# A float32 convolution and MLP: the second matrix with activations as the stationary operand, in a phase of its own

### What is the reference?

```python
# x [4, 4096, 192], weight_gen [4, 4096, 8, 7]; w_in [192, 2048], w_out [2048, 192]; all float32
w = softmax(weight_gen, axis=-1)              # over the 7 taps
x_pad = concatenate([zeros(B, 6, D), x], 1)
out = einsum('bshk,bskhg->bshg', w, x_pad[:, idx, :].reshape(B, S, K, H, D // H))
x = out.reshape(16384, 192)
h = x @ w_in
return (h / (1 + exp(-h))) @ w_out
```

### What was edited?

In the second matrix g becomes the stationary operand, 128 units by 128 tokens, and w_out streams: 384 columns (its high and low parts) against `g_high`, and 192 (its high part) against `g_low`. A tile is four groups of 128 tokens of 16 such pairs. The sums of a group lie with tokens on partitions in one bank of a ring of two; ScalarE copies 192 columns of it, VectorE adds the other 192 and writes rows of tokens, with no transposes (the last step of the convolution puts the tokens in the order that this needs). TensorE does all of the first matrix for a tile, then all of the second. `g_high` and `g_low` hold all 16 chunks, the ring of hidden banks grows from 4 to 6, `g_full` keeps 6 chunks, and x is held once, so that the next tile's x is rounded after the first phase. The store of a tile is four transfers, and VectorE's and ScalarE's orders of work are set anew, with their own lists for the first tiles.

```diff
-    H_RING, G_RING = 4, 8
+    H_RING, FULL_RING = 6, 6
+    GROUPS = N // P
+    OUT_RING = 2
...
+    ROUND_FIRST = ("round", "copy", "exp", "copy", "copy", "copy")
...
+    STEADY = {"conv": [0, 0, 1, 0, 0, 1, 0, 0, 1, 0, 0, 0, 0, 0, 0, 0], "act": ROUND_FIRST,
+              "end": ("split", "take") + ("next",) * 4 + ("take",) + ("next",) * 4 + ("take",) + ("next",) * 2 + ("take",)}
...
-        x_high = [sb(f"x_high{b}", [P, 4, N], F32R) for b in range(2)]
-        x_low = [sb(f"x_low{b}", [P, 4, N], F32R) for b in range(2)]
-
-        g_full = sb("g_full", [P, G_RING, N])
-        g_high = sb("g_high", [P, G_RING, N], F32R)
-        g_low = sb("g_low", [P, G_RING, N], F32R)
...
+        x_high = sb("x_high", [P, 4, N], F32R)
+        x_low = sb("x_low", [P, 4, N], F32R)
+
+        g_full = sb("g_full", [P, FULL_RING, N])
+        g_high = sb("g_high", [P, CH, N], F32R)
+        g_low = sb("g_low", [P, CH, N], F32R)
...
-                pe.wait_ge(g_high_ready, unit * CH + (2 * p - 2) if free is None else free)
+                if 2 * p >= H_RING:
+
+                    pe.wait_ge(g_high_ready, unit * CH + (2 * p + 2 - H_RING))
...
-            def sums_main(j, place, n, last_part=True):
-
-                c, (g, gn) = chunk_of(j), place
-                start, stop = j == 0, j == CH - 1
-                for r, rows in enumerate(ROW_HALVES):
-                    nc.tensor.matmul(out_a[r][:, n], w_out_high[rows, c, :], g_high[rows, g, gn], start=start, stop=False)
-                for r, rows in enumerate(ROW_HALVES):
-                    nc.tensor.matmul(out_a[r][:, n], w_out_low[rows, c, :], g_high[rows, g, gn], start=False, stop=False)
-                for r, rows in enumerate(ROW_HALVES):
-                    last = nc.tensor.matmul(out_a[r][:, n], w_out_high[rows, c, :], g_low[rows, g, gn], start=False, stop=stop)
...
+            def first_products(unit, n):
+                for p in range(CHUNK_PAIRS):
+                    high_part(unit, p, n)
+                    low_part(unit, p, n)
+
+            def token_sums(k, j):
+
+                c, tokens = chunk_of(j), slice(k % GROUPS * P, (k % GROUPS + 1) * P)
+                out = out_bank[k % OUT_RING]
+                both = out[:, 0:2 * D].rearrange("p (s d) -> p s d", s=2)
+                if j == 0 and k >= OUT_RING:
+
+                    pe.wait_ge(out_taken, k + 1 - OUT_RING)
+                nc.tensor.matmul(both, g_high[:, j, tokens], w_out[:, :, c, :], start=j == 0, stop=False)
+                done = nc.tensor.matmul(out[:, 0:D], g_low[:, j, tokens], w_out_high[:, c, :], start=False, stop=j == CH - 1)
+                if j == CH - 1:
+                    done.then_inc(sums_ready, 1)
...
+            def second_by_group(unit, groups):
+
+                for k in groups:
+                    for j in range(CH):
+                        if k == groups.start:
+                            pe.wait_ge(g_low_ready, unit * CH + (j + 1))
+                        token_sums(k, j)
...
+            first_products(1, RIGHT)
+            second_by_chunk(1, range(2, GROUPS))
+            for t in range(1, TILES):
+                first_products(t + 1, WHOLE)
+                second_by_group(t + 1, range(t * GROUPS, (t + 1) * GROUPS))
...
+            def copy_part(k):
+
+                act.wait_ge(sums_ready, k + 1)
+                nc.scalar.activation(part[:, k % OUT_RING, :], out_bank[k % OUT_RING][:, D:2 * D], ACT.Copy).then_inc(parts_copied, 1)
...
-            def take_out(t):
-
-                dve.wait_ge(parts_copied, t * 2 + 1)
-                nc.vector.tensor_tensor(sum_a[:, :], out_a[0][:, :], part_a[:, :], ALU.add).then_inc(out_taken, 1)
...
+            def take(k):
+
+                t, g = k // GROUPS, k % GROUPS
+                if g == 0 and t >= 2:
+                    dve.wait_ge(out_stored[t % 2], stored(t % 2, t // 2))
+                dve.wait_ge(parts_copied, k + 1)
+                rows = rows_out[t % 2][:, :, g * DQ:(g + 1) * DQ]
+                by_quarter = [b.rearrange("p (q d) -> p q d", q=Q) for b in (out_bank[k % OUT_RING][:, 0:D], part[:, k % OUT_RING, :])]
+                nc.vector.tensor_tensor(rows, *by_quarter, ALU.add).then_inc(out_taken, 1)
```

More of the change, by code:

```diff
@@ L91, in conv_mlp_program, with order_of, started @@
     TURN_1, SPLIT_1 = 7, 10
[L92 to L99, removed]
+    SHIFT_1 = 14
+    TAKE_1 = 1
+    MAX_AT, SHIFT_AT, TURN_AT = 4, 6, 10
+    LATER = [0] * CH
+    ROUND_FIRST = ("round", "copy", "exp", "copy", "copy", "copy")
+    AT_2 = {"conv": [0, 0, 1, 0, 0, 1, 0, 1, 0, 1, 0, 0, 1, 0, 1, 0], "act": ("copy", "copy", "round", "copy", "exp", "copy"),
+            "end": ("conv",) * 4 + ("take",) + ("conv",) * 3 + ("turn", "split", "shift", "take") + ("next",) * 2 + ("take", "next", "take")}
+    AT_3 = {"conv": [0, 0, 1, 0, 0, 1, 0, 1, 0, 1, 0, 0, 1, 0, 1, 0], "act": ("copy", "round", "copy", "copy", "copy"),
+            "end": ("conv",) * 4 + ("turn", "take", "split", "take") + ("next",) * 4 + ("take", "next", "take")}
+    AT_4 = {"conv": [0, 0, 1, 0, 1, 0, 1, 0, 1, 0, 1, 0, 1, 0, 1, 0], "act": ("copy", "round", "exp", "copy", "copy", "copy"),
+            "end": ("conv", "turn", "take", "split") + ("next",) * 4 + ("take",) + ("next",) * 3 + ("take", "next", "take")}
+    AT_5 = {"conv": [0, 1, 0, 1, 0, 1, 0, 1, 0, 1, 0, 0, 0, 0, 0, 0], "act": ROUND_FIRST,
+            "end": ("split", "take") + ("next",) * 4 + ("take",) + ("next",) * 4 + ("take",) + ("next",) * 2 + ("take",)}
+    STEADY = {"conv": [0, 0, 1, 0, 0, 1, 0, 0, 1, 0, 0, 0, 0, 0, 0, 0], "act": ROUND_FIRST,
+              "end": ("split", "take") + ("next",) * 4 + ("take",) + ("next",) * 4 + ("take",) + ("next",) * 2 + ("take",)}
+    UNITS = TILES + 1
+    def order_of(unit):
+        return {2: AT_2, 3: AT_3, 4: AT_4, 5: AT_5}.get(unit, STEADY)
+    def started(unit):
+        return sum(order_of(unit)["end"].count("next") for _ in range(unit >= 2))
+    assert all(started(u - 1) + sum(order_of(u)["conv"]) + order_of(u)["end"].count("conv") == NCONV for u in range(2, 9))
+    assert NEXT_WIDE + sum(WIDE_AT_1) == 2 * WIDE
     def ops_at(counts, c, start=0):
@@ L214, in conv_mlp_program @@
         x_low_ready = sem("x_low_ready")
[L215 to L218, removed]
+        high_swapped = sem("high_swapped")
+        high_rem_moved = sem("high_rem_moved")
+        low_swapped = sem("low_swapped")
+        low_rem_moved = sem("low_rem_moved")
         first_high_swapped = sem("first_high_swapped")
@@ L286, in low_cols, with stored @@
             return slice(k * LOW_COLS, (k + 1) * LOW_COLS)
+        def stored(half, tiles):
+            return 16 * Q * (tiles + (half == 0))
         block = ctx.enter_context(nc.Block())
@@ L299, in load_x, with store @@
                              ).then_inc(x_loaded[half], 16)
[L301 to L305, removed]
+            def store(t):
+                parts = 2 if t == 0 else 1
+                run = GROUPS // parts * DQ
+                sp.wait_ge(out_taken, (t + 1) * GROUPS)
+                for part_no in range(parts):
+                    for j in range(Q):
+                        col = t * TD + part_no * (TD // 2) + j * run
+                        sp.dma_start(out_lanes[:, col:col + run].rearrange("(q l) d -> l q d", q=Q),
+                                     rows_out[t % 2][j * L:(j + 1) * L, :, part_no * run:(part_no + 1) * run]
+                                     ).then_inc(out_stored[t % 2], 16)
             sp.dma_start(gen[:, 0:FIRST_ITEMS.stop * K], gen_lanes[:, 0:FIRST_ITEMS.stop * K]).then_inc(gen_first_loaded, 16)
@@ L342, in pair @@
[L342 to L363, removed]
+            def moves(unit, n):
+                sp.wait_ge(x_high_ready, 2 * unit - 1)
+                swap(sp, x_high, n, high_swapped)
+                sp.wait_ge(x_high_ready, 2 * unit)
+                move_rem(sp, x_high, n, high_rem_moved)
+                if unit >= EARLY:
+                    sp.wait_ge(x_low_ready, 2 * unit - 1)
+                    swap(sp, x_low, n, low_swapped)
+                    sp.wait_ge(x_low_ready, 2 * unit)
+                    move_rem(sp, x_low, n, low_rem_moved)
@@ new lines, in load_next_gen @@
+            def load_next_gen(pair_no):
+                sp.wait_ge(softmax_steps, (pair_no - 1) * SOFTMAX + 2)
+                load_gen(pair_no)
+            sp.wait_ge(conv_steps, WIDE + 2)
+            load_x(2, 0)
+            load_next_gen(1)
+            moves(1, RIGHT)
+            sp.wait_ge(conv_steps, 3 * WIDE + 2)
+            load_x(3, 1)
+            load_next_gen(2)
+            moves(2, WHOLE)
+            for t in range(1, TILES):
+                store(t - 1)
+                if t + 3 < TILES:
+                    sp.wait_ge(conv_steps, muls_done(t + 1))
+                    load_x(t + 3, (t + 1) % 2)
+                if t % 2 == 1 and (t + 5) // 2 < PAIRS:
+                    load_next_gen((t + 5) // 2)
+                if t + 1 < TILES:
+                    moves(t + 2, WHOLE)
```

(231 more changed lines are left out.)

257 lines of the change are left out of this document (57 added, 200 removed).

### What did one profiled run look like?

One profiled execution on the slowest core, in us unless ns is written; L12 is line 12 of the kernel. 1 busy time (PEld: TensorE's weight loads), 2 busy tenths in 40 slices (PEclk: granted clock), 3 DMA queues, 4 the chain that ended last, 5 costly groups with the idle time before them and its releaser, 6 DMA issues.

```text
span 1137.4 us, 25015 instructions
## 1 busy us (share of the span) xinstructions
PE 1120.5 (99%) x10078; PEld 932.4 (82%) x10078; DVE 907.9 (80%) x1341; ACT 660.8 (58%) x1253; POOL 17.3 (2%) x36
## 2 busy tenths in 40 slices
PE   7999999999999999999999999999999999999997
PEld 6888888888888888888888888888888888888886
DVE  7979878788787877878878788887888788787742
ACT  6656646564565656556565565646656565465553
POOL 4100000000000000000000000000000000000000
PEclk9999999999999999999999999999999999999999
DMA  6302122212122211222211222121222111221010
GB/s 203 76 29 76 59 67 71 79 43 64 44 71 79 71 42 52 57 79 71 70 43 52 65 71 79 52 60 42 68 79 71 47 50 55 79 70 50 17 52 15
DMA packets 34518, 71.61 MB, mean 63 GB/s; under 512 B 6224, under 2 KB 9920, under 8 KB 34432
## 3 DMA queue, kind: packets, MB, share of 16 engines
q1 hardware_dynamic: 32496, 66.21, 19.8%
q0 software_dynamic: 1344, 3.45, 1.1%
q10 hardware_dynamic: 592, 0.60, 0.2%
HBM read 24.10 MB, written 12.58 MB: 32 GB/s over the span
## 4 chain that ended last, share of the span: by engine, by line
PE 94%; DVE 4%; ACT 1%; DMA 1%; ACTq 0%; issue 0%; SPq 0%
PE h_bank L436 15%; PE h_bank L413 15%; PE h_bank L415 15%; PE out_a L450 10%; PE out_a L454 10%; PE out_a L452 10%; PE out_b L465 10%; PE out_b L463 10%; DVE g_low L871 1%; DVE terms L802 1%; DMA x_high<-x_high 1%; DVE terms L832 0%; DVE terms L807 0%; PE h_bank L594 0%; PE h_bank L498 0%; DVE conv L837 0%
## 5 line engine op out<-in xcount | busy, mean ns | idle before, releaser
L626 ACT ACTIVATE g_full<-h_bank 128x512 f32<-128x512 f32 (+1 forms) x512 | 305.3, 596 | 440.6 <-PE h_bank L436 440.6
L871 DVE TENSOR_TENSOR g_low<-g_full,g_high 128x512 fp32r<-128x512 f32 (+1 forms) x512 | 345.5, 676 | 213.3 <-ACT g_high L627 213.1
L627 ACT ACTIVATE g_high<-h_bank 128x512 fp32r<-128x512 f32 (+1 forms) x512 | 306.8, 599 | 0.0
L413 PE MATMUL h_bank<-x_high,w_in_high 64*128 64x512 f32 (+1 forms) x1536 | 296.7, 383 | 2.8 <-DMA x_high<-x_high 2.8
L415 PE MATMUL h_bank<-x_high,w_in_low 64*128 64x512 f32 (+1 forms) x1536 | 296.5, 383 | 0.0
L436 PE MATMUL h_bank<-x_low,w_in_high 64*128 64x512 f32 (+1 forms) x1536 | 213.5, 383 | 0.0
L450 PE MATMUL out_a<-g_high,w_out_high 64*128 64x512 f32 (+1 forms) x1056 | 203.9, 382 | 1.7 <-DVE sum_a L877 0.8
L452 PE MATMUL out_a<-g_high,w_out_low 64*128 64x512 f32 (+1 forms) x1056 | 203.2, 380 | 0.0
L454 PE MATMUL out_a<-g_low,w_out_high 64*128 64x512 f32 (+1 forms) x1056 | 203.2, 380 | 0.0
L463 PE MATMUL out_b<-g_high,w_out_rem 64*128 64x512 f32 (+1 forms) x1056 | 202.7, 380 | 0.0
L465 PE MATMUL out_b<-g_low,w_out_rem 64*128 64x512 f32 (+1 forms) x1056 | 202.7, 380 | 0.0
(11 more groups left out here) (96 smaller groups left out, 499.7 us busy)
## 6 DMA issues: line engine op xcount, KB each, us to landing
x_win<-in_x_lanes SPq DMA_DIRECT2D x31, 528.0 KB, 3.7
x_high<-x_high SPq DMA_DIRECT2D x124, 128.0 KB, 2.9
x_low<-x_low SPq DMA_DIRECT2D x120, 128.0 KB, 3.0
out_lanes<-rows_out SPq DMA_DIRECT2D x32, 384.0 KB, 2.3
gen<-in_gen_lanes SPq DMA_DIRECT2D x15, 224.0 KB, 3.7
w_out_raw<-in_w_out_main POOLq DMA_DIRECT2D x2, 512.0 KB, 5.9
w_in_raw<-in_w_in_main POOLq DMA_DIRECT2D x8, 64.0 KB, 3.1
w_out_rem_raw<-in_w_out_rem POOLq DMA_DIRECT2D x2, 256.0 KB, 6.9
```

The lines of the kernel that those rows point to most:

```text
L413: nc.tensor.matmul(h[r], w_in_high[rows, slot, cols], xh[rows, x_slot, n], start=slot == 0, stop=False)
L626: nc.scalar.activation(g_full[:, c % G_RING, n], h, ACT.Silu)
L627: nc.scalar.activation(g_high[:, c % G_RING, n], h, ACT.Silu).then_inc(g_high_ready, 1)
L871: nc.vector.tensor_tensor(g_low[:, s, n], g_full[:, s, n], g_high[:, s, n].bitcast(F32), ALU.subtract).then_inc(g_low_ready, 1)
```

### How long did it take before?

| what | value |
|---|---|
| median of 3 runs | 1139.47 us (1138.5 to 1139.52) |
| the profiled execution | 1139.33 us, span 1137.4 us, granted clock 0.997 |
| TensorE matmul, busy | 1120.5 us, 99% |
| TensorE weight load, busy | 932.4 us, 82% |
| VectorE, busy | 907.9 us, 80% |
| ScalarE, busy | 660.8 us, 58% |
| chain of waits that ended last | 94% TensorE, 4% VectorE, 1% ScalarE, 1% DMA |

### Faster or slower?

Run time went up by 1.7%.

The changed kernel takes 1158.96 us (median of 4 runs, 1157.49 to 1160.18) against 1139.33 us (median of 4 runs), a ratio of 1.0174 with a 95% interval of 1.0160 to 1.0189. It is slower by 1.7%, clear of the noise though within the 2% that count as the same, where a gain of 3% was forecast. The profiled execution took 1159.54 us, span 1157.7 us.

The account below looks back on a forecast made before the run. TensorE, busy for 99% of the span, was taken to set the pace. From 1139.5 us, 33 came off for the tiles and 2 for the end, and 3 were added for small gaps: about 1107 us, range 1088 to 1138.

Parts of the forecast that it names:

- a pair at 0.267 us: Second matrix, matmuls of 384 and 192 columns at 2.4 GHz: 0.267 us each, 17.1 us for 64, against 18.1 us before.
- the weight load hides behind the 192 columns: Second matrix: the weight load hides behind 192 columns in the earlier kernel's warm-up, so it was expected to hide here.
- the hoped-for gain: Second matrix on TensorE: 1.0 us removed from a tile, 33 us from 32 tiles.
- the 3 us that were allowed for small gaps: Between the two phases: slack of about 1 us is thin, turn and softmax fall late; 3 us added in all.
- What the prediction feared: Every tile: VectorE gives the last g_low 2 us late, or next x late; 31 gaps of 1.5 us, about 1153 us.
- the last g_low: Second phase: ready some 2.9 us after the first phase's last product, needed by the first group only after 15 pairs, 4.0 us.
- The end: End of the kernel: 192 columns to take instead of two full banks and two transposes, saving about 2 us.
- The start: Start of the kernel: expected to stay about even, with no term in the sum.

### Why was the prediction wrong?

In the second matrix the changed kernel runs pairs of full-height matmuls, 384 and 192 columns with a weight load each, where the kernel before ran passes of two half-height matmuls side by side. The prediction costed a pair at 0.267 us, by halving the 0.533 us that the warm-up of the kernel before takes for such a pair at 1.2 GHz, and said that the weight load hides behind the 192 columns. **That step failed, in its reason and in its number, and the price of the pair is the main cause of the outcome.** The pair took 0.2845 us, 64 pairs 18.21 us, so that the second matrix gained nothing on the 80 passes of 18.13 us. That is 36 of the 52 us by which the forecast was too low, and the whole of the hoped-for gain; the loss that is left comes from the changes between the two phases and from the start, below.

The reason: the load does not hide. The load of a 128 by 128 stationary tile takes about 0.11 us, 192 columns 0.080 us, and the rest of the load stands in front of the next 384 columns. With the columns split 288 and 288, as many in all, the load hid, the pair took 0.266 us and the kernel 1123.9 us, 35 us less than with 384 and 192 and faster than the kernel before; with 384 and 128 it took 1161.0 us, no less than with 192.

The warm-up rows already said so, had the loads been read beside the matmuls. Weight loads of the kernel before in the warm-up:

```profile
6.39 0.33 PEld L594 LDWEIGHTS h_bank<-warm 128*128 128x128 f32 x1
6.60 0.33 PEld L595 LDWEIGHTS h_bank<-warm 128*128 128x128 f32 x1
6.92 0.33 PEld L594 LDWEIGHTS h_bank<-warm 128*128 128x128 f32 x1
```

The load that starts with the 192 columns holds the next load back by 0.21 us, and the 384 columns take 0.32 us from there: 0.21 + 0.32 = 0.53 us, which 576 columns at 1.2 GHz, 0.48 us, are not. The 0.16 us between two matmul starts, which the prediction took for a hidden load, is only where the record of the next matmul begins. (The granted clock reads 1.00 in this stretch; that the level is 1.2 GHz is read from 384 columns in 0.32 us, and the pair of 384 and 128 took the same 0.533 us where the granted clock was 0.50.)

The number: halving carried the exposed load over unseen, since half of 0.21 + 0.32 is 0.267. What it missed is some 0.018 us a pair that shows only at full clock. With 384 and 128 columns one and the same trace has both levels: 0.533 us a pair at a granted clock of 0.50 and 0.287 us at 1.00, 0.020 us more than half. Likewise a pass of 512 columns takes 0.2266 us at full clock, 0.013 us more than its columns, but at half clock 0.42 us, no more than its columns (0.427 us). What this time consists of no run shows. That a pair with the load hidden took 0.266 us, about the 0.267 us of the forecast, is a coincidence: it is 0.240 us of columns and twice 0.013 us.

The Trainium skill, "TensorE: Matmul & The Clock Gate", section "LDWEIGHTS (loading the stationary operand)", gives a load as columns over 1.2 GHz, whatever the rows; an estimate by that for 128 columns is 0.107 us. The trace agrees at full clock, 0.11 us, and not in the slow warm-up, where it is 0.21 us.

The second cause is a cost that the prediction did not have: the new phases alternate half-height and full-height matmuls, which the kernel before never did in its steady tiles. A change to half height and back cost 0.38 us where it was added alone (93 half-height passes against 93 full-height matmuls of as many columns, 1211.4 against 1176.4 us). In the changed kernel 0.44 us of a tile lie at its two changes, some 12 us in the 28 steady tiles, against the 3 us that were allowed for small gaps. The Trainium skill, "TensorEngine Tiling (Array Packing)", section "Tiling Modes", says that a change of tiling mode drains TensorE. The trace agrees: around an added half-height pass no load starts for 0.16 and 0.25 us, until the stream before has run out, and the price is the 0.38 us.

What the prediction feared, that ScalarE, VectorE or the next x would come late in each tile, did not happen: in the steady tiles TensorE waits for nobody, and in the tile that starts at 593.74 us the last g_low (VectorE, from 612.50 us, 0.69 us long) was done 2.86 us after the second phase began at 610.33 (2.9 forecast). The end was about right: from the start of the last matmul to the end of the span are 4.67 us instead of 6.38, so 1.7 us were saved and 2 forecast. The start was not even: by the first phase of tile 4 the changed kernel is 7.6 us behind (it starts at 174.18 us; before, that tile's first pass was at 162.02 us with 20 passes of the tile before it still to do, 4.53 us). Timeline of TensorE in the first phase of tile 1 of the kernel after:

```profile
62.52 0.51 PE L432 MATMUL h_bank<-x_high,w_in_high 64*128 64x512 f32 x2 [1.70 <-DMA x_high<-x_high]
...
66.35 0.79 PE L453 MATMUL h_bank<-x_low,w_in_high 64*128 64x512 f32 x2 [0.92 <-DMA x_low<-x_low]
66.95 0.63 PE L432 MATMUL h_bank<-x_high,w_in_high 64*128 64x512 f32 x2
67.37 0.63 PE L434 MATMUL h_bank<-x_high,w_in_low 64*128 64x512 f32 x2
```

TensorE waits for the moved x; then, from 64.0 to 70.8 us, the granted clock is 0.50, and a pass takes 0.42 us, the 1.2 GHz level. Of the 7.6 us, 0.8 had gathered when tile 1 began, and tiles 1, 2 and 3 added 3.7, 2.2 and 0.9. That x is held once and rounded only after the first phase is the likely reason; no run tried it, and the shares of waits and clock were not separated.

The account of the 20.3 us between the two spans: 7.6 us at the start, 28 tiles of 0.514 us (0.08 in the pairs, 0.44 at the changes of phase), 14.4 us, and 1.7 us saved at the end. Against the forecast, which was 52 us too low, it is 36 us from the pair (2048 of 0.2845 instead of 0.267 us), about 9 us from the changes of phase (12 less the 3 allowed) and about 7 us from the start.

### What carries over to other kernels?

Count weight loads beside columns. A matmul that streams for less time than a load lasts leaves the rest of the load in front of the next matmul, so of two unequal streams with a load each the short one is charged as the load. Here 192 columns were too few and 288 were enough; an estimate from the load's 0.11 us at 2.4 GHz puts the border at some 260. The even split took 3% less time, but it left out 48 channels of the result and added a product that the kernel does not want, so it prices the exposed load and is no remedy as it stands. Do not halve a time that was taken at half clock: the pairs here came out 0.018 to 0.020 us above the half. Before a tiled matrix and a full-height one are put in turns, price the change of height (0.38 us there and back) times its number.

### What did the runs show of the hardware?

- The start of a matmul's record is not the start of its stream: the record of the 384 columns began 0.09 us after the start of its weight load, before the 0.11 us of that load were over, and the time showed up before the next matmul.
- The load followed the clock: 0.21 us from load to load in the warm-up, where 384 columns take 0.32 us (1.2 GHz), 0.11 us at 2.4 GHz.
- Streams with a load each took 0.013 us more than their columns at full clock (0.2266 us for a pass of 512, 0.133 us for 288 columns) and nothing more at half clock (0.42 us for a pass of 512).
- With 128 streamed columns in place of 192 the pair grew from 0.2845 to 0.287 us; why it grew was not looked into.
